# Two matrix products on TensorE, taken turn by turn instead of nine by nine

## What was changed

The nine matmuls of the first product and the nine of the second are issued alternately, one of each, wherever a step has both. The waits for the low part of part i-3 and for the output banks stand in front of the same matmuls of the second product as before. Every accumulation keeps its own order. The first three steps of all (which have no second product) and the last three second products stay as they are.

```diff
--- before.py
+++ after.py
@@ -906,35 +906,39 @@
 
             @block.tensor
             def _(pe):
-                def three(dst, wt_h, wt_l, in_h, in_l, start, stop):
-
-                    pe.matmul(dst, wt_l, in_h, start=start, stop=False)
-                    pe.matmul(dst, wt_h, in_l, start=False, stop=False)
+                def product(n, dst, wt_h, wt_l, in_h, in_l, start, stop):
+
+                    if n == 0:
+                        return pe.matmul(dst, wt_l, in_h, start=start, stop=False)
+                    if n == 1:
+                        return pe.matmul(dst, wt_h, in_l, start=False, stop=False)
                     return pe.matmul(dst, wt_h, in_h, start=False, stop=stop)
 
-                def hidden(st, tb, i):
+                def hidden_may_start(st, tb, i):
 
                     k = (tb + st * NTB) * NF + i
-                    h1, l1 = first_of(wh[st % 2]), first_of(wl[st % 2])
-                    cs = slice(i * P, (i + 1) * P)
-
                     if st < NS1:
                         pe.wait_ge(h_read, k + 1)
                     elif st == NS1 and isinstance(tb, int) and i < NH:
                         pe.wait_ge(h_read, k + 1)
                     else:
                         pe.wait_ge(g_ready, k + 1)
-                    for c in range(KC):
-                        mm = three(h_bank[i % NH][:], h1[:, c, cs], l1[:, c, cs], xh[:, c, tok_of(tb)],
-                                   xl[:, c, tok_of(tb)], c == 0, c == KC - 1)
-                    mm.then_inc(h_ready, 1)
-
-                def outputs(st, f, j):
+
+                def hidden(st, tb, i, c, n):
+
+                    h1, l1 = first_of(wh[st % 2]), first_of(wl[st % 2])
+                    cs = slice(i * P, (i + 1) * P)
+                    mm = product(n, h_bank[i % NH][:], h1[:, c, cs], l1[:, c, cs], xh[:, c, tok_of(tb)],
+                                 xl[:, c, tok_of(tb)], c == 0, c == KC - 1)
+                    if c == KC - 1 and n == 2:
+                        mm.then_inc(h_ready, 1)
+
+                def outputs(st, f, j, n):
 
                     h2, l2 = second_of(wh[st % 2]), second_of(wl[st % 2])
                     cs = slice(j * P, (j + 1) * P)
-                    return three(o_bank[:, j, :], h2[:, f, cs], l2[:, f, cs], gh[:, f % NH, :],
-                                 gl[:, f % NH, :], f == 0, f == NF - 1)
+                    return product(n, o_bank[:, j, :], h2[:, f, cs], l2[:, f, cs], gh[:, f % NH, :],
+                                   gl[:, f % NH, :], f == 0, f == NF - 1)
 
                 def token_block(st, tb, before):
                     n = tb + st * NTB
@@ -943,15 +947,21 @@
                     if st == NS1:
                         pe.wait_ge(x_ready, tb + 1)
                     for i in range(NF):
-                        hidden(st, tb, i)
+                        hidden_may_start(st, tb, i)
                         if i < LAG and not before:
+                            for j in range(KC):
+                                for p in range(3):
+                                    hidden(st, tb, i, j, p)
                             continue
                         f = (i - LAG) % NF
-                        pe.wait_ge(g_ready, n * NF + i - LAG + NH + 1)
                         for j in range(KC):
-                            if f == 0:
-                                pe.wait_ge(o_read, n * KC + j + 1)
-                            mm = outputs(st if i >= LAG else before[0], f, j)
+                            for p in range(3):
+                                hidden(st, tb, i, j, p)
+                                if j == 0 and p == 0:
+                                    pe.wait_ge(g_ready, n * NF + i - LAG + NH + 1)
+                                if f == 0 and p == 0:
+                                    pe.wait_ge(o_read, n * KC + j + 1)
+                                mm = outputs(st if i >= LAG else before[0], f, j, p)
                         mm.then_inc(o_done, 1)
 
                 token_blocks(pe, token_block)
@@ -960,7 +970,8 @@
                     for f in range(NF - LAG, NF):
                         if j == 0:
                             pe.wait_ge(g_ready, (NST * NTB - 1) * NF + f + NH + 1)
-                        mm = outputs(NST - 1, f, j)
+                        for p in range(3):
+                            mm = outputs(NST - 1, f, j, p)
                     mm.then_inc(last_done, 1)
```

## What the kernel has to compute

```python
# attention: y = q . S, with a complex decayed state S, from 5 inputs (2, 8, 768, 48)
x = attn_out.transpose(0, 2, 1, 3).reshape(1536, 384)

# first feed-forward: w_in (384, 2048), w_out (2048, 384)
h = x @ w_in
g = np.maximum(h, 0.0) + np.log1p(np.exp(-np.abs(h)))      # softplus
x = g @ w_out

# second feed-forward: 4 experts, w1 (4, 384, 1024), w2 (4, 1024, 384)
p = domain_probs / (domain_probs.sum(-1, keepdims=True) + 1e-09)
for e in range(4):
    h = np.maximum(x @ w1[e], 0.0)
    out += p[:, e:e + 1] * (h @ w2[e])
```

## Where the time went without the edit

| | before |
|---|---|
| median of three executions | 849.14 us |
| span of the profiled execution | 843.7 us |
| mean granted TensorE clock | 0.935 |
| TensorE matmuls busy | 780.1 us (92%), 3636 |
| VectorE busy | 411.5 us (49%) |
| ScalarE busy | 290.2 us (34%) |
| GpSimd busy | 339.6 us (40%) |
| TensorE busy, 350 to 450 us | 98.46 of 100 us, clock 1.00 |
| TensorE busy, 450 to 550 us | 100.00 of 100 us, clock 1.00 |

### One profiled run, no edit

The page is one execution under the profiler, slowest core; times in us unless marked ns, Lnnn a source line. Parts: engine busy times, 40 slices in busy tenths (PEclk is TensorE's granted clock), DMA queues, the critical chain, the costliest instruction groups (busy, mean ns, idle before and its releaser), DMA issues.

```text
span 843.7 us, 10450 instructions
## 1 busy us (share of the span) xinstructions
PE 780.1 (92%) x3636; PEld 645.7 (77%) x3636; DVE 411.5 (49%) x624; ACT 290.2 (34%) x487; POOL 339.6 (40%) x275
## 2 busy tenths in 40 slices
PE   1489887899889999999999999999999999999998
PEld 0288776788878787788888888888888888788886
DVE  4998999997435765746553212212122122121222
ACT  5676566754244435345532111111111111111110
POOL 2665655572157333580005154262462452520210
PEclk9976778775789999999999999999999999999999
DMA  3213211320041111130001020120110101000111
GB/s 102 64 60 103 75 59 59 92 88 20 1 152 51 50 50 50 50 102 12 0 0 51 1 62 24 38 63 14 50 43 27 56 26 37 12 13 0 50 35 52
DMA packets 22627, 39.94 MB, mean 47 GB/s; under 512 B 2880, under 2 KB 10688, under 8 KB 22592
## 3 DMA queue, kind: packets, MB, share of 16 engines
q1 hardware_dynamic: 20768, 33.20, 12.9%
q0 software_dynamic: 1824, 6.29, 2.3%
HBM read 37.10 MB, written 2.36 MB: 47 GB/s over the span
## 4 chain that ended last, share of the span: by engine, by line
PE 66%; issue 2%; DVE 2%; POOL 1%; DMA 0%; DVEq 0%; POOLq 0%
PE o_bank L911 11%; PE h_bank L911 11%; PE o_bank L913 11%; PE o_bank L912 11%; PE h_bank L913 11%; PE h_bank L912 11%; POOL wh L137 0%; DVE gl L845 0%; DVE acc L859 0%; DMA dpe<-dp 0%; DVE gf L839 0%; DVE sp L833 0%; DVE yo L863 0%; POOL wl L140 0%; DVE yo L903 0%
## 5 line engine op out<-in xcount | busy, mean ns | idle before, releaser
L888 DVE SCALAR_TENSOR_TENSOR gl<-h_bank,gh 128x512 fp32r<-128x512 f32 x96 | 66.4, 691 | 295.0 <-ACT gh L811 295.0
L911 PE MATMUL h_bank<-xh,wl 128*128 (+1 forms) x432 | 171.9, 398 | 3.6 <-DVE ones L823 3.5
L911 PE MATMUL o_bank<-gh,wl 128*128 128x512 f32 x432 | 170.0, 394 | 3.9 <-DVE gl L845 3.9
L811 ACT ACTIVATE gh<-h_bank 128x512 fp32r<-128x512 f32 x96 | 57.4, 598 | 337.4 <-PE h_bank L913 337.4
L913 PE MATMUL h_bank<-xh,wh 128*128 (+1 forms) x432 | 171.2, 396 | 0.0
L912 PE MATMUL h_bank<-xl,wh 128*128 (+1 forms) x432 | 170.3, 394 | 0.0
L913 PE MATMUL o_bank<-gh,wh 128*128 128x512 f32 x432 | 168.9, 391 | 0.0
L912 PE MATMUL o_bank<-gl,wh 128*128 128x512 f32 x432 | 168.8, 391 | 0.0
L140 POOL TENSOR_TENSOR wl<-stg,wh 128x512 f32 (+1 forms) x72 | 98.3, 1366 | 9.6 <-POOL wh L137 7.6
L911 PEld LDWEIGHTS o_bank<-gh,wl 128*128 128x128 f32 x432 | 81.1, 188 | 23.7 <-DVE gl L845 5.6
L911 PEld LDWEIGHTS h_bank<-xh,wl 128*128 128x128 f32 x432 | 81.7, 189 | 22.7 <-issue 3.9
(11 more groups left out here) (101 smaller groups left out, 965.9 us busy)
## 6 DMA issues: line engine op xcount, KB each, us to landing
stg<-weights SPq DMA_DIRECT2D x72, 256.0 KB, 2.6
dpe<-dp POOLq DMA_DIRECT2D x15, 256.0 KB, 3.6
t_ar<-re_rows SPq DMA_DIRECT2D x12, 192.0 KB, 2.4
t_ai<-im_rows SPq DMA_DIRECT2D x12, 192.0 KB, 2.5
t_q<-q_rows SPq DMA_DIRECT2D x12, 192.0 KB, 3.7
t_k<-k_rows SPq DMA_DIRECT2D x12, 192.0 KB, 3.8
t_v<-v_rows SPq DMA_DIRECT2D x12, 192.0 KB, 2.6
yo<-dp POOLq DMA_DIRECT2D x3, 768.0 KB, 4.8
```

Of the source, the lines that this page charges most:

```text
L811: act.activation(gh[:, f % NH, :], h_bank[f % NH][:], ACT.Relu).then_inc(g_hi, 1)
L888: dve.scalar_tensor_tensor(gl[:, f % NH, :], h_bank[f % NH][:], 0.0, gh[:, f % NH, :].bitcast(F32), ALU.max, ALU.subtract).then_inc(g_read ...
L911: pe.matmul(dst, wt_l, in_h, start=start, stop=False)
```

## Timing with the edit

Run time went up by 14.4%.

The changed kernel takes 969.33 us (median of four executions, 964.08 to 973.85) against 848.99 us before: a ratio of 1.144, 95% interval 1.1383 to 1.1498. It is slower by 120 us.

What follows compares the result with a forecast made beforehand. TensorE was taken as the bound in the feed-forward stages. From 849 us: +81 softplus waits, +3 softplus block starts, +22 ReLU block starts, +6 restarts, -4 old waits absorbed = 957 us, range 940 to 985.

Steps and rivals of the forecast that it cites:

- The matmuls themselves keep their rate: Feed-forward stages: matmuls on one bank and matmuls changing bank are 0.23 us apart alike, so no gain in rate.
- 46 softplus steps lose 1.77 us each, 81 us: Softplus stages: TensorE newly waits about 1.77 us for the low part in each of 46 steps, 81 us.
- Five softplus block starts lose 0.6 us more: Five softplus block starts: the copy of the first output bank, 0.6 us, comes on top, 3 us.
- twelve ReLU block starts 1.8 us each: ReLU stages: at 12 block starts the first output bank is read behind the low part, 1.8 us with handovers, 22 us.
- 63 restarts of TensorE at 0.1 us, 6 us: TensorE: restarting 63 times at an estimated 0.1 us gives 6 us.
- The clock: Softplus stages: gaps of 1.8 us in each 5.9 could lower the granted clock, adding tens of us; outside the sum.
- The way to the other side: Feed-forward: matmuls 0.213 us apart give back 44 us; with overlapped vector work and nearly no wait, 810 us; faster 3%.

## Afterwards

### Why the prediction was right

The main cause: alternating ends the first product with the step and not in its middle, so about 2 us of vector work that used to run behind nine matmuls now runs while TensorE stands still. In the changed kernel its waits before a second product are 99.0 us, against 3.9 us before. When in the changed kernel only VectorE's order was changed, so that the low part no longer stood behind the new first product, the time fell from 969.3 to 879.5 us and the waits for low parts from 69.0 to 4.0 us. When the remaining waits were removed as well (nine-and-nine order in the 18 steps that restart the output banks, and the reciprocal cut in two), the kernel, which still alternates in all other steps, took 840.5 us, a ratio of 0.9918 to the kernel before.

- **The matmuls themselves keep their rate.** Forecast from equal distances with and without a change of bank. The rows that it named show one distance only, across a change of product; the rest of the trace before bears it out, with 0.2308 us within a product and 0.2304 us across the change (2292 and 276 undisturbed distances). Right: undisturbed matmuls are 0.2307 us apart before and 0.2300 us after. A kernel that alternates nothing but runs the second product first took 1012.2 us, so alternation was not needed for the loss.
- **46 softplus steps lose 1.77 us each, 81 us.** The forecast: from the start of the first product's last matmul the low part takes 2.41 us, and TensorE wants it after 0.69 us. That leaves 1.72 us; the last 0.05 us is the handover from VectorE to TensorE, which the prediction did not name and which measured 0.06 us. Right: 46 steps wait (41 for the low part, 5 for an output bank on top), and a plain one has 2.00 us between two matmuls where 0.23 stood. The 41 lost 75.6 us, 1.84 us each. With three of each product in turn the wait is 0.68 us instead of 1.61, as the four more matmuls of cover make it, and the kernel took 910.2 us.
- **Five softplus block starts lose 0.6 us more, twelve ReLU block starts 1.8 us each.** Right: the softplus ones wait up to 2.2 us against 1.6 in a plain step, and a ReLU one has 2.03 us between matmuls, 1.80 too many. The five lost 11.9 us with the wait of a plain step in it, as forecast (5 x 1.77 + 3), and the twelve 20.9 us, where 22 was. With alternation in the ReLU stages alone the kernel took 867.4 us, 19 us over the kernel before.
- **63 restarts of TensorE at 0.1 us, 6 us.** Right in size: the matmul after a wait is followed after 0.34 and not 0.23 us, 55 more such distances than before, 5.8 us. The count of 63 took the five softplus block starts twice, since such a step waits once and not twice: 58 steps wait.
- **The clock.** The prediction kept it out of the sum and named it as what could add tens of us. It did fall, seven times, behind waits, and cost 9.5 us, less than "tens". This is the term that the sum lacked: with 108 us forecast, the feed-forward stages lost 118.2 us in the profiled executions. The time, 969.3 us, is 12 us over the 957 us forecast, mostly for this reason; the start of the feed-forward stages also differs between profiles of kernels with the same attention by up to 15 us (229 to 244 us), so the last 2 or 3 us are not assigned to a cause.
- **The way to the other side,** a gain to 810 us, needed matmuls 0.213 us apart and vector work that overlapped. Neither came: the distance stayed at 0.230 us, and it stayed there too (0.2295 us) in the kernel whose waits were removed.

### What to carry to other kernels

In a software pipeline, the place in a step where a product ends is part of the schedule: before reordering matmuls, follow the consumer's in-order queue from that place to the next thing the matmul engine asks for, and compare this with the matmuls in between. A consumer that does the new item's work before the old item's makes the old result later than the lag between them suggests; here moving one subtraction forward was worth 90 us in the changed kernel and 4 us in the kernel before. One more step of lag removed the same waits (69.0 to 0.6 us), but the kernel took 905.9 us and not 879.5, since its gaps at the block starts were longer (1.84 and 2.2 us, against 1.6) and 11 of them were followed by the lower clock. Waits on the bounding engine should be counted with what its clock does after them.

### What the hardware showed that was not expected

Gaps of about 2 us on TensorE could be followed by a fall of the granted clock from 2.4 GHz to 1.2 GHz for 2.5 to 3.5 us (4.7 us behind a gap of 3.60 us, and 5.1 us behind one of 3.38 us), with matmuls of 512 columns 0.43 us apart and not 0.23. The Trainium skill states in "TensorE: Matmul & The Clock Gate" (Part 1: The HAM clock gate) that the gate which follows the engine's activity has just these two levels and none between. The traces agree: the granted clock reads 0.50 or 1.00 of full speed, and the distances of undisturbed matmuls lie at 0.23 or at 0.43 us.

What TensorE had done before each fall in the feed-forward stages, apart from the start of these stages:

| kernel | gaps | stretches at the lower clock | gap before them |
|---|---|---|---|
| three of each in turn | mostly 0.68 us, longest 2.3 | 0 | |
| alternating, low part first | 1.3 to 1.64 us mostly | 0 | |
| alternating in ReLU stages only | 1.54 to 1.64 us mostly | 0 | |
| alternating, low part first, nine and nine at block starts | six, 0.8 to 3.38 us | 2 | 2.32 and 3.38 us |
| alternating, nine and nine at block starts | 1.5 to 2.4 us mostly, longest 4.14 | 5 | 2.01 to 4.14 us |
| alternating (the change) | 1.5 to 2.23 us | 7 | 1.83 to 2.23 us |
| alternating, four steps apart | 1.83 to 2.22 us mostly | 11 | 1.83 to 2.21 us |
| nine second-product matmuls first | 1.98 to 3.12 us mostly | 18 | 1.98 to 2.67 us |

No stretch followed a gap of 1.64 us or less, and behind longer gaps only some were followed by one: in the changed kernel a gap of 1.87 us at 311.78 us was not, and the next, of 1.83 us at 318.04 us, was; with the second product first even a gap of 3.12 us was not. What decides between them the runs do not show. The length of the single gaps can thus matter more than their sum: with four steps between the products the waits cost 7 us more than with the low part first (41.1 against 34.3 us), but the feed-forward time was 24 us longer (662.7 against 638.5 us), and the lower clock made 15.9 us of that.
